# A layered attention and mixture kernel: one PSUM table of powers, the last dense block by row tile, and another order around the routed experts

**Trace summary.** The page is one execution under the profiler, slowest core; times in us unless marked ns, Lnnn a source line. Parts: engine busy times, 40 slices in busy tenths (PEclk is TensorE's granted clock), DMA queues, the critical chain, the costliest instruction groups (busy, mean ns, idle before and its releaser), DMA issues.

```text
span 1283.5 us, 22575 instructions
## 1 busy us (share of the span) xinstructions
PE 1195.7 (93%) x8490; PEld 1081.2 (84%) x8490; DVE 562.9 (44%) x1374; ACT 307.0 (24%) x665; POOL 387.4 (30%) x309
## 2 busy tenths in 40 slices
PE   4888999999999999999999999999947789999996
PEld 4777899999999999999999999999836678888996
DVE  8998222222222222222222237666664466666511
ACT  4776111111111111111111111111102133333451
POOL 5999200004300002500001700000004345565883
PEclk9999999999999999999999999999955789999998
DMA  6883200001100000200000100000012333343530
GB/s 249 309 300 112 82 0 0 0 1 49 50 0 0 0 0 25 74 0 0 0 0 0 37 37 25 25 24 10 15 60 83 117 105 99 116 135 92 168 104 31
DMA packets 28021, 81.25 MB, mean 63 GB/s; under 512 B 3664, under 2 KB 7120, under 8 KB 27856
## 3 DMA queue, kind: packets, MB, share of 16 engines
q1 hardware_dynamic: 24912, 71.32, 16.9%
q0 software_dynamic: 3072, 9.44, 2.2%
HBM read 71.31 MB, written 9.44 MB: 63 GB/s over the span
## 4 chain that ended last, share of the span: by engine, by line
PE 83%; DVE 9%; issue 5%; POOL 2%; DMA 0%; ACT 0%; DVEq 0%; SPq 0%; ACTq 0%; POOLq 0%
PE ps L1045 26%; PE ps L1047 25%; PE ps L1046 25%; PE ps L1107 2%; DVE att L619 1%; DVE rs L603 1%; DVE ks L598 1%; DVE xs L627 1%; POOL w_lo L497 1%; PE ps L1121 1%; PE ps L1155 1%; PE ps L997 0%; DVE at_least L810 0%; POOL xg L503 0%; DVE st_sum L652 0%
## 5 line engine op out<-in xcount | busy, mean ns | idle before, releaser
L684 DVE SCALAR_TENSOR_TENSOR h_lo<-ps,h_hi 128x512 fp32r<-128x512 f32 x192 | 132.6, 691 | 473.9 <-ACT h_hi L368 473.7
L1045 PE MATMUL ps<-w_hi,h_hi 128*128 128x384 f32 x960 | 329.1, 343 | 1.2 <-DVE h_lo L684 1.2
L1047 PE MATMUL ps<-w_hi,h_lo 128*128 128x384 f32 x960 | 324.0, 337 | 0.0
L1046 PE MATMUL ps<-w_lo,h_hi 128*128 128x384 f32 x960 | 323.2, 337 | 0.0
L1045 PE MATMUL ps<-xs,w_hi 128*128 (+1 forms) x768 | 298.1, 388 | 9.3 <-POOL w_lo L497 6.4
L1047 PE MATMUL ps<-xs,w_lo 128*128 (+1 forms) x768 | 295.4, 385 | 0.0
L1046 PE MATMUL ps<-xs,w_hi 128*128 (+1 forms) x768 | 295.1, 384 | 0.0
L368 ACT ACTIVATE h_hi<-ps 128x512 fp32r<-128x512 f32 x192 | 115.2, 600 | 680.3 <-PE ps L1047 680.3
L497 POOL TENSOR_TENSOR w_lo<-w_raw,w_hi 128x768 fp32r<-128x768 f32 x64 | 116.0, 1835 | 284.2 <-ACT w_hi L377 283.8
L423 POOL TENSOR_TENSOR w_hi<-w_raw,zero_t 128x768 fp32r<-128x768 f32 x26 | 38.2, 1468 | 515.4 <-PE ps L1047 515.4
L1045 PEld LDWEIGHTS ps<-w_hi,h_hi 128*128 128x128 f32 x960 | 181.0, 189 | 8.5 <-issue 1.6
(11 more groups left out here) (159 smaller groups left out, 1003.4 us busy)
## 6 DMA issues: line engine op xcount, KB each, us to landing
w_raw<-experts SPq DMA_DIRECT2D x96, 384.0 KB, 3.4
rkv<-rkv_tok SPq DMA_DIRECT2D x24, 576.0 KB, 5.5
rk<-rk_t SPq DMA_DIRECT2D x24, 512.0 KB, 4.4
x_rows<-x_tok SPq DMA_DIRECT2D x6, 768.0 KB, 3.5
wg_b<-w_gate_rows SPq DMA_DIRECT2D x1, 1536.0 KB, 6.3
xg<-x_rows,idx POOLq DMA_INDIRECT x24, 3.2
out<-yo,idx POOLq DMA_INDIRECT x24, 2.6
u_b<-u_rows SPq DMA_DIRECT2D x1, 192.0 KB, 2.8
```

The source lines that it names most:

```text
L684: eng.scalar_tensor_tensor(out=h_lo[:, f % SLOTS, :], in0=ps[:, 4 + f % SLOTS, :], scalar=0.0, in1=h_hi[:, f % SLOTS, :].bitcast(fp32), op ...
L1045: eng.matmul(out, a_hi, b_hi_, start=first, stop=False)
L1046: eng.matmul(out, a_hi, b_lo_, start=False, stop=False)
L1047: return eng.matmul(out, a_lo, b_hi_, start=False, stop=last)
```

**Old kernel.**

- time, median of 3 (lowest, highest): 1286.45 us (1286.11, 1291.55)
- profiled execution: own time, span: 1285.54 us, 1283.5 us
- mean granted TensorE clock: 0.964 of full speed
- busy share: TensorE, VectorE, ScalarE, GpSimd: 93%, 44%, 24%, 30%
- last attention tile's low part ends: 124.97 us
- VectorE on shares and routing tables: 125.16 to about 131.7 us
- first `h_lo` starts: 132.17 us
- last dense matmul ends; logits copied to `keys`: 928.8 us; 935.34 us
- first matmul of the routed experts: 977.89 us
- last matmul; last of three scatters issued: 1271.87 us; 1277.51 us

**Reference program.**

```python
# r, k, v (4, 8, 768, 48); w, u (8, 48)
for t in range(768):                                  # decayed linear attention
    cur = einsum('bhd,bhe->bhde', u * k[t], v[t])
    y[t] = einsum('bhd,bhde->bhe', r[t], state + cur)
    state = w[..., None] * state + einsum('bhd,bhe->bhde', k[t], v[t])
x = y as 3072 tokens x 384
p = probs / (probs.sum(-1) + 1e-9)                    # dense mixture, 4 experts, F = 1024
x = sum_e p[:, e] * (relu(x @ w1[e]) @ w2[e])
logits = x @ w_gate                                   # routed mixture, 8 experts, F = 1024
for tok, e in pairs by falling logit:                 # each expert takes exactly 384 tokens
    if tok is free and e has room: assign tok to e
out[mask_e] = relu(x[mask_e] @ w1[e]) @ w2[e]
```

**Modification.**

- **Powers.** The tables were made from w^-64 by a scan over 128 steps, a product and a reciprocal of 512 columns. Now a scan makes w^0 to w^64, and a reciprocal of half the table gives the other half. One table in PSUM serves the queries; the keys read it backwards. A copy of it in SBUF (`pow_ks`) is for the transposes only.
- **Batches.** The last tile of a batch no longer makes a state sum, and the first one copies instead of adding.
- **Loads.** Refills of keys and queries leave out the 32 rows of padding; the first loads swap two places.
- **Tables.** The shares of the dense mixture are worked out ahead of the last attention tile's low part, and the routing's constants between the low parts of the first dense block.
- **Last dense block.** Its last two down products go row tile by row tile, each followed by its addition, transposes and logits.
- **Routed order.** The first gather stands ahead of the weight splits; in the first slot all splits stand ahead of the second gather; place and spots go ahead of the next preference; the last slot's last products, evictions and scatters go block by block.

```diff
-        pow_r = ps[:, 7, :].rearrange("p (a t) -> p a t", a=PAIRS)
+        powers = ps[:, 7, :].rearrange("p (a t) -> p a t", a=PAIRS)
+        pow_r, pow_k = powers, powers[:, :, ::-1]
...
-                load(rk, rk_t, g + SLOTS, c % SLOTS, a_rk)
+                for lo, _ in HEADS:
+                    eng.dma_start(rk[lo:lo + D, c % SLOTS, :, :], rk_t[g + SLOTS, lo:lo + D, :, :]).then_inc(a_rk[c % SLOTS], 16)
...
-            step(eng.reciprocal(sq[:, 1, :], sq[:, 0, :]))
-            for _ in range(6):
-                step(eng.tensor_tensor(sq[:, 1, :], sq[:, 1, :], sq[:, 1, :], ALU.mult))
...
+                scan = eng.tensor_tensor_scan(steps_w[:, a, 1:CH // 2 + 1], sq[:, 0, a:a + 1].to_broadcast([P, CH // 2]), zeros_f[:, 0:CH // 2],
+                                              1.0, ALU.mult, ALU.add)
...
-            eng.reciprocal(pow_k[:], pow_k[:]).then_inc(a_pk, 1)
+            eng.tensor_copy(powers[:, :, CH // 2:CH], steps_w[:, :, 0:CH // 2])
+            step(eng.reciprocal(powers[:, :, 0:CH // 2][:, :, ::-1], steps_w[:, :, 1:CH // 2 + 1]))
+            eng.tensor_copy(pow_ks[:], pow_k).then_inc(a_pk, 1)
...
-                eng.tensor_tensor(flat(ks[:, par]), rk[:, slot, 1, :], flat(pow_k[:]), ALU.mult).then_inc(a_ks, 1)
+                eng.tensor_tensor(ks[:, par], by_pair(rk[:, slot, 1, :]), pow_k, ALU.mult).then_inc(a_ks, 1)
...
+                    if c < NS:
...
+                        if c == 0:
+                            eng.tensor_copy(st_sum[:], added).then_inc(a_sm, 1)
+                        else:
+                            eng.tensor_tensor(st_sum[:], st[:], added, ALU.add).then_inc(a_sm, 1)
...
+                    if last and c == NC - 2:
+                        shares()
...
+            def ending(n, down_rows):
...
+                rows(0)
+                rows(1)
+                turn(0)
+                rows(2)
+                turn(1)
+                rows(3)
+                logits(0)
+                turn(2)
+                logits(1)
+                turn(3)
+                logits(2)
+                logits(3)
...
-                weights(s, LOOK)
-                weights(s, LOOK + 1)
+                ahead = FT if s == 0 else LOOK + 2
+                for f in range(LOOK, ahead):
+                    weights(s, f)
                 if s + 1 < E2:
                     gather(s + 1, [(p_tk, 2 * s + 1)])
...
-            for f in range(LOOK):
-                weights(0, f)
             gather(0, [])
+            weights(0, 0)
+            weights(0, 1)
             for c in range(KC):
                 rows(0, c)
+            for f in range(2, LOOK):
+                weights(0, f)
...
-            scatter(E2 - 1, 2 * E2 - 1)
+            then_dma((p_tk, 2 * E2 - 1))
+            for b in range(QB):
+                eng.wait_ge(m_y, (E2 - 1) * QB + QB + (b + 1))
+                put(E2 - 1, b)
```

More of the change, by code:

```diff
@@ L287, in _ @@
             eng.dma_start(p_raw[:], probs).then_inc(c_in, 16)
[L288 to L294, removed]
+            for g in range(NC, TILES - SLOTS):
+                refill(g // NC, g % NC)
+                if (g - NC) % 2 == 0:
+                    f = (g - NC) // 2
+                    eng.dma_start(w_raw[:, f, :], experts[f]).then_inc(w_in[f], 16)
             with eng.Fori(1, E1) as e:
@@ L366, in _ @@
                     eng.wait_ge(b_l1, k0 + (f + 1))
-                    eng.wait_ge(b_l2, k0 + (f + 2))
+                    eng.wait_ge(b_l2, k0 + (f + (2 if f < 2 else 1)))
                     eng.activation(h_hi[:, f % SLOTS, :], ps[:, 4 + f % SLOTS, :], ACT.Relu).then_inc(b_hi, 1)
-            for c in range(0, KC, 2):
-                eng.wait_ge(l_ps, c + 1)
-                eng.activation(x2_t[:, c, :], ps[:, c, :], ACT.Copy).then_inc(l_ev[0], 1)
+            for t in range(TPB):
+                eng.wait_ge(l_ps, t + 1)
+                eng.activation(x2_t[:, :, t * P:(t + 1) * P], ps[:, TURNED_AT[t], 0:DM].rearrange("p (c t) -> p c t", c=KC),
+                               ACT.Copy).then_inc(l_ev, 1)
             def weights(s, f):
@@ L399, in slot @@
                         rows(s + 1, c)
-                eng.wait_ge(b_l2, s * FT + (K0 + FT + SLOTS))
+                if not final:
+                    eng.wait_ge(b_l2, s * FT + (K0 + FT + SLOTS))
                 if not isinstance(s, int) or s > 0:
@@ L435, in prep_kp @@
             def prep_kp(n, c):
[L436 to L438 removed]
+                slot, n = c % NC, n + c // NC
+                par = slot % 2
+                if slot == NS:
+                    return
+                eng.wait_ge(a_in[slot], n * 16 + 16)
+                eng.wait_ge(a_kv, n * NS + max(slot + 1, 2))
                 eng.tensor_tensor(kp[:, par, :, :, 0:D].rearrange("p a b d -> p (a b) d"),
@@ L458, in sequence @@
                         prep_kp(n, c + 2)
-                    if not (last and c == NC - 1):
-                        eng.wait_ge(a_sm, g + 2)
+                    if c < NS:
+                        eng.wait_ge(a_sm, n * NS + c + 2)
                         eng.wait_ge(a_yp, g + (1 + SLOTS))
[L463 to L466, removed]
+                        eng.tensor_tensor(st[:], st_sum[:], w_end[:], ALU.mult).then_inc(a_st, 1)
                     if last and c + EARLY + 1 >= NC and c + 1 < NC:
@@ L513, in slot @@
                     scatter(s - 1, 2 * s)
-                weights(s, LOOK)
-                weights(s, LOOK + 1)
+                ahead = FT if s == 0 else LOOK + 2
+                for f in range(LOOK, ahead):
+                    weights(s, f)
                 if s + 1 < E2:
                     gather(s + 1, [(p_tk, 2 * s + 1)])
-                for f in range(LOOK + 2, FT):
+                for f in range(ahead, FT):
                     weights(s, f)
@@ L553, in _ @@
             eng.memset(zeros_f[:], 0.0)
+            eng.memset(steps_w[:, :, 0:1], 1.0)
             eng.memset(ones_f[:], 1.0)
             eng.memset(zero_t[:], 0.0)
-            eng.memset(cum[:], 0.0)
+            step(eng.memset(cum[:], 0.0))
             eng.sem_inc(m_lo, SLOTS)
-            step(eng.memset(left[:], float(sum(range(E2)))))
             for s, n in ((a_at, 2), (a_tk, 1), (a_dg, SLOTS), (a_cd, 2), (a_lo, 2), (a_sm, 1), (b_lo, SLOTS), (b_y, TPB)):
@@ L638, in _, with shares, tables @@
             prep_rs(0, 1)
-            decays()
             sum_own(0, 2)
+            def shares():
+                eng.wait_ge(c_in, 16 * 3)
+                step(eng.tensor_reduce(p_sum[:, 0, :], p_raw[:], AX.X, ALU.add))
+                step(eng.tensor_scalar(p_sum[:, 1, :], p_sum[:, 0, :], 1e-9, None, ALU.add))
+                step(eng.reciprocal(p_sum[:, 0, :], p_sum[:, 1, :]))
+                step(eng.tensor_tensor(p_n[:], p_raw[:].rearrange("p j e -> p e j"),
+                                       p_sum[:, 0:1, :].to_broadcast([P, E1, TILES]), ALU.mult))
+            def tables(f):
+                if f == 1:
+                    for t in range(STEPS):
+                        eng.memset(units[:, t, :], UNITS[t])
+                    eng.memset(minus[:], -1 / P)
+                    eng.memset(taken_p, 0.0)
+                    eng.memset(taken[:], 0.0)
+                    eng.memset(left, float(sum(range(E2))))
+                if f == 2:
+                    eng.tensor_scalar(digits[:], iota_b[:, 0:64], 1 / P, None, ALU.mult)
+                    eng.tensor_scalar(prio_s[:], prio, 1 / P, None, ALU.mult)
+                if f == 3:
+                    eng.tensor_copy(prio_p, prio)
+                    eng.tensor_copy(ones_p, ones_f[:])
+                if f == 4:
+                    for i in range(2):
+                        table = eng.tensor_scalar(first_c[:, i, :], iota_b[:, 0:64], UNITS[i * STEPS // 2], None, ALU.mult)
+                    step(table)
             def sequence(n, last=False):
@@ L659, in _, with low_parts @@
             sequence(B - 1, last=True)
[L660 to L681, removed]
+            def low_parts(n, between=None, final=False):
                 for f in range(FT):
@@ L685, in low_parts, with add @@
                                              in1=h_hi[:, f % SLOTS, :].bitcast(fp32), op0=ALU.max, op1=ALU.subtract).then_inc(b_lo, 1)
-                    if between:
+                    if between and not (final and f == FT - 1):
                         between(f)
-                eng.wait_ge(b_l2, n * FT + (FT + SLOTS))
-            def add(n, tb):
+                if not final:
+                    eng.wait_ge(b_l2, n * FT + (FT + SLOTS))
+            def add(n, tb, final=False):
                 for t in range(TPB):
+                    if final and t < TPB - 1:
+                        eng.wait_ge(l_end, t + 1)
+                    elif final:
+                        eng.wait_ge(b_l2, n * FT + (FT + SLOTS))
                     here = x_tok[:, bass.ds(tb * TPB + t, 1), :].rearrange("p a d -> p (a d)")
@@ L694, in add, with first_expert @@
```

(99 more changed lines are left out.)

93 lines of the change are left out of this document (49 added, 44 removed).

**Outcome.** New time over old: 0.9737, so faster.

| | before | after |
|---|---|---|
| time, median of 4 (lowest, highest) | 1287.43 us (1286.11, 1291.55) | 1253.17 us (1252.23, 1258.35) |
| ratio, 95% interval | | 0.9737 (0.9702 to 0.9772) |
| profiled execution: own time, span | 1285.54 us, 1283.5 us | 1252.23 us, 1250.0 us |

What follows compares the result with a forecast made beforehand. The prediction took VectorE and GpSimd to pace the attention, with GpSimd limiting after the change. Its terms, 10 + 4 + 5 + 2.5 + 8 + 3, about 32 us, were shaded to 30, giving 1256 us, range 1245 to 1269.

Steps and rivals of the forecast that it cites:

- Attention, forecast 10 us: Attention stage: ks in the rs form saves 12 to 13 us of VectorE; GpSimd then limits, so 10 us, not 14.
- the 4.25 that the prediction names: Attention stage: the pace of about 4.25 us a tile, said to be set by both VectorE and GpSimd.
- Why the key product got shorter: Attention: key product, 1230 ns from SBUF, takes the query product's form with powers in PSUM, 674 ns.
- the rival, that it would triple the key product for 59 us in all: Attention: backward PSUM read triples the key product's 1230 ns, 59 us over 24 tiles, about 1323 us; chance of slower 0.03.
- Tables of powers, forecast 4 us: Ahead of attention: reciprocal (3.36 us) on half the elements, scan of half length, a chain of squarings gone; 4 us.
- Start and end of the dense mixture, forecast 3 + 2 us: Dense stage: VectorE work moved from before first h_lo, about 3 us; last block turned and scored by row tile, 2 us.
- First routed product, with the gather ahead of the weight splits, forecast 2.5 us: Before the first routed product: 7.10 us of GpSimd weight splits stand before the gather; gather first gives 2.5 us.
- Routed products, forecast 5 us for a wait + 3 us for the clock: Routed products, 1010 to 1015 us: splits issued before the second gather give back 5 us, perhaps 3 more by the clock.
- the prediction's 3 us for the clock: Routed products: without the wait for w_lo TensorE's clock, at 0.56 there, needn't fall; perhaps 3 us more.
- Tail, scattered block by block, forecast 3 us: End of the kernel: scattering block by block saves 3 us.

**Why the prediction came true, and where it was wrong.**

The time and the direction were right (1256 us forecast, 1253.2 us measured, inside the range of 1245 to 1269). Two of its terms, the largest ones, were wrong by about 10 us each, in opposite directions, so that the total came this close was luck: with the attention's loads left whole, the kernel took 1245.0 us, at the very edge of the range.

**Main cause.** The largest part of the 34.3 us comes from the routed stage. Its new orders alone, put into the kernel before, made it 13.8 us faster (1285.5 to 1271.7 us; 9.5 to 15.0 by the interval). In the two traces the routed products and the tail behind them gave 18.8 and 3.2 us. Single pieces: all weight splits of the first slot ahead of the second gather, put into the kernel before alone, 5.1 us (taken out of the kernel after, TensorE waits 6.4 us for them again and the kernel takes 9.6 us more); the tail, scattered block by block, 11.6 to 8.4 us; the first table of indices about 4 us earlier behind the logits, of which 2.2 us are left at the first product. Less time at half clock adds to it, as told below. The rest is 5.0 us before the first scores and 4.2 us of the dense mixture with its end.

**Attention, forecast 10 us, measured 0.1 (110.3 to 110.2 us): wrong.** (The same attention took 104.7 us in the kernel after with its first slot's splits moved back, so the gain is 0 to 6 us from trace to trace.) The step that failed is that VectorE and GpSimd set the pace and nothing else would. Before the change they did, busy 99 and 94 of 100 us, at 4.4 us from one key product to the next (not the 4.25 that the prediction names), and their work did shrink as forecast: the key product from 1230 to 678 ns, GpSimd's product of keys and queries from 1385 to 1009 ns. The prediction says nothing of the loads. The change cuts each 512 KB load of keys and queries, leaving out its padding, into two of 48 partitions. Those bring fewer bytes and take the DMA engines longer: from 20 to 100 us they were busy at a share of 0.99 at 261 GB/s. With whole loads, padding and all, put back into the kernel after, the share was 0.84 at 303 GB/s, the attention 98.0 us long and the kernel 1245.0 us. With the halves kept but the padding loaded too, the attention took 124.5 us and the kernel 1269.4 us. In the kernel after the key products came every 3.8 us from 23 to 42 us, much as with whole loads (every 3.9 us), but every 4.6 us from there on. So the gain was there, 12 us, and was lost in the loads. TensorE's mean clock in the attention also fell, from 1.00 to 0.94; with whole loads it is back at 1.00, and what share of the 12 us is the clock's no run separates. On the Trainium skill's page SBUF - State Buffer, section The DMA port swizzle, partitions 0 to 63 reach only 8 of 16 ports, and 64 to 127 the other 8; by that rule each half load is slow, and the two runs with halves agree. No run here tells the ports from the mere number of transfers.

**Why the key product got shorter: right.** The prediction took the query product's 674 ns, one operand in PSUM, as the price of the new form, and it measured 678, with the query product at 681. Read backwards, this table costs no more than forwards; the rival, that it would triple the key product for 59 us in all, fell. With the powers back in SBUF and whole loads, the key product took 1119 ns, GpSimd's product 1357 ns, and the attention 8.4 us more (106.4 against 98.0 us). The other 4 us to the 110.3 of before belong to the rest of the change in this stage, which no run takes apart. The Trainium skill's page SBUF - State Buffer, section Who interferes with whom, says that a VectorE instruction with two SBUF inputs contends with a GpSimd instruction that reads SBUF; these traces agree, on both engines.

**Tables of powers, forecast 4 us: 5.0 measured (15.1 to 10.1 us).** The reciprocal, now of half the table, went from 3.36 to 1.67 us.

**Start and end of the dense mixture, forecast 3 + 2 us: 2.4 + 3.5 measured, near enough.** From the end of the last attention tile's low part to the first product down it is 5.6 us instead of 8.0 (121.55 to 127.2 and 124.97 to 133.0 us); from there to the logits, 798.8 instead of 802.3 us. TensorE's first up products now start ahead of that low part, so part of the first gain lies in the attention's stretch.

**First routed product, with the gather ahead of the weight splits, forecast 2.5 us: 2.2 measured** (42.6 to 40.4 us behind the logits).

**Routed products, forecast 5 us for a wait + 3 us for the clock, measured 18.8: mis-sized.** The 5 us for the wait were right. The prediction put the later slots at nothing. Each of them got 1 us shorter (37.03 to 36.00 us): 0.4 us by order, the low part of the hidden values (`h_lo`) no longer standing behind the last operations of a search's end (`close`), and 0.6 with one of these, which took 1187 ns for one element a partition, at 154 ns with its operand in PSUM. From the third table of indices to the last matmul that is some 4 us. And the first tables of indices come earlier.

What remains, up to 9 us, goes with the clock. In the trace of the kernel after, the half clock lasted some 55 us of the first 125 behind the logits; with whole loads, in an execution where it lasted some 80, the same instructions from the logits to the last matmul took 324.5 us instead of 315.6. That is not only the luck of one trace. By the mean clock of every execution, the kernel before spent 82 to 95 us at half clock (most often 92); the kernel after 73 to 75 in three of four, 13 of them in the attention of the one that was traced; with whole loads 62 to 67 in three of four. So this gain is in the medians too, and the prediction's 3 us for the clock were too few. Its reason for them, that the clock needn't fall without the wait for the splits, is not shown: with the wait taken away alone the mean clock behind the logits only went from 0.66 to 0.69, while with the wait put back into the kernel after three of four executions had 88 to 94 us at half clock. Which part of the change shortens the half clock stays open.

**Tail, scattered block by block, forecast 3 us: 3.2 measured** (11.6 to 8.4 us).

**What to carry to other kernels.**

When a stage is paced by an engine, and a change unburdens it, look at once at who stands next: here the DMA engines, busy at 0.93 from 40 to 60 us already before the change, and made slower by the same change. Fewer bytes were not a cheaper load here: a padded load over all 128 partitions beat two tight ones over 48. When two kernels differ by some 10 us, compare their mean clock over all executions and not in one trace. In a queue that also issues DMAs which wait, put ahead whatever doesn't depend on the wait, and read a small instruction's length before its size: one element took 1.2 us with its operand in SBUF and 0.15 us with it in PSUM.

**What the hardware showed that was not expected.**

- The refills of keys and queries, of the same bytes, cut at partition 64, from 20 to 100 us: 252 GB/s at a DMA share of 1.03, against 303 GB/s at 0.84 whole.
- A VectorE update of one element in each partition with both inputs in SBUF took 1187 ns (median of seven) and 147 ns where GpSimd was idle; with one input in PSUM it took 154 ns at most. One of the long ones ended within 0.02 us of the GpSimd split that ran when it began.
- The same program differed by 9 us in its routed stage between two executions, with TensorE at 1.2 GHz for some 80 and 55 us of 125, and another by 5.5 us in an attention limited by its loads (110.2 and 104.7 us). Four executions of one kernel took 1239.9 to 1249.2 us with 62 to 87 us at half clock.
